# Skipping empty expert tails, shorter expert loops, padding and weight loads in another order: attention and two mixture-of-experts layers on one core

## The diff under test

Four parts. (1) The plan gets the row TAIL (1 where an expert has a tail). PE loads the eight values into registers and computes the w1 halves and the w2 part of a tail only under `If(tails[e] > 0)`; under `If(tails[e] < 1)` it writes zeros with a few bf16 matmuls instead (`nothing_for`) and gives the same signals. (2) The plan gets BIG_PAIRS, the number of pairs with a full tile, and every engine's loop over pairs ends there instead of at 4. (3) Only the regions of experts 0 and 1 are padded ahead of the first row loads. The other six follow: on SP behind `load_tails(1)`, on ACT directly. (4) ACT issues the layer 2 tail weights of expert 0 before the last double tile of layer 1 and those of expert 1 behind it. Those of expert 2 move to SP in layer 2, ahead of `load_tails(2)`.

```
-            with eng.Fori(0, E // 2) as pair:
+            pairs = eng.value_load(plan[m][0:1, BIG_PAIRS, 0:1], min_val=1, max_val=E // 2)
+            with eng.Fori(0, pairs) as pair:
...
-                pad_regions(sp, m, 0)
+                pad_region(sp, m, 0, padded_first[m])
...
-                sp.wait_ge(padded[m], 16 * E)
+                sp.wait_ge(padded_first[m], 16 * SUB)
...
                 load_tails(1)
+                for e in range(SUB, E, 2):
+                    pad_region(sp, m, e, padded[m])
                 if m == 0:
                     for e in (3, 4):
                         load_tail_w1(sp, m, e)
                         load_tail_w2(sp, m, e)
+                else:
+                    load_tail_w1(sp, m, 2)
+                    load_tail_w2(sp, m, 2)
+                sp.wait_ge(padded[m], 16 * (E - SUB))
                 load_tails(2)
...
+                    if m == 0 and n == TP:
+                        act.wait_ge(L.tile_done, n)
+                        load_tail_w1(act, 1, 0)
+                        load_tail_w2(act, 1, 0)
...
                 if m == 0:
-                    act.wait_ge(L.tile_done, TP + 1)
-                    for e in range(3):
-                        load_tail_w1(act, 1, e)
-                        load_tail_w2(act, 1, e)
+                    act.wait_ge(L.tail_half_done, TP)
+                    load_tail_w1(act, 1, 1)
+                    load_tail_w2(act, 1, 1)
...
+                V.tensor_scalar(plan[m][:, TAIL, :], padded_counts[:, :], P, P.bit_length() - 1, op0=ALU.bitwise_and,
+                                op1=ALU.logical_shift_right)
...
+                tails = [pe.value_load(plan[m][0:1, TAIL, e:e + 1], min_val=0, max_val=1) for e in range(E)]
...
+                def nothing_for(dst, signal):
+                    for at in range(0, dst.shape[1], P):
+                        last = T.matmul(dst[:, at:at + P], ones_b[:, :], before[:, :], start=True, stop=True)
+                    last.then_inc(signal, 1)
...
+                        for half in range(2):
+                            with pe.If(tails[e] > 0):
+                                tail_w1_half(n, s, half)
+                            with pe.If(tails[e] < 1):
+                                nothing_for(tail_h_ps(s, half), L.tail_h_done)
...
+                        with pe.If(tails[e] > 0):
+                            tail_w2_sub(n, s)
+                        with pe.If(tails[e] < 1):
+                            pe.wait_ge(L.tail_h_ready, 2 * SUB * (n - 1) + 2 * s + 2)
+                            nothing_for(y_ps[:, s * C:(s + 1) * C], L.tile_done if s == SUB - 1 else L.tail_half_done)
```

More of the change, by code:

```diff
@@ L191, in build @@
         order_i = sb("order_i", [P, E], I32)
-        PAD_ROW, TAIL_ROW, TILES, EXPERT = 0, 1, 2, 3
-        plan = [sb(f"plan_{m}", [P, 4, E], I32) for m in range(2)]
+        is_big = sb("is_big", [P, E])
+        big_count = sb("big_count", [P, 1])
+        big_i = sb("big_i", [P, 1], I32)
+        PAD_ROW, TAIL_ROW, TILES, EXPERT, TAIL, BIG_PAIRS = 0, 1, 2, 3, 4, 5
+        plan = [sb(f"plan_{m}", [P, 6, E], I32) for m in range(2)]
         ps = ctx.enter_context(nc.psum_tensor("ps", [P, 8, 512], F32))
@@ L266, in build @@
         plan_ready = sem("plan_ready")
+        padded_first = [sem(f"padded_first{m}") for m in range(2)]
         padded = [sem(f"padded{m}") for m in range(2)]
@@ L398, in each_tile, with pad_region @@
                             behind(pair, par, first)
[L400 to L405, removed]
+        def pad_region(eng, m, e, signal):
+            row = eng.value_load(plan[m][0:1, PAD_ROW, e:e + 1], min_val=e * CAP, max_val=e * CAP + TOK)
+            dst = xbuf[m][bass.ds(row, PADROWS), :]
+            eng.dma_start(dst.rearrange("(p s) r -> p (s r)", s=SUB), pad_rows[:, :, :].rearrange("p s r -> p (s r)")).then_inc(signal, 16)
         @block.sync
@@ L777, in _ @@
                 act.wait_ge(plan_ready, m + 1)
-                pad_regions(act, m, 1)
+                pad_region(act, m, 1, padded_first[m])
+                for e in range(SUB + 1, E, 2):
+                    pad_region(act, m, e, padded[m])
                 take_tail_xT(L, 1)
@@ L1075, in make_plan @@
                 V.tensor_scalar(plan[m][:, TILES, :], order_i[:, :], E.bit_length() - 1, None, op0=ALU.logical_shift_right)
-                V.tensor_scalar(plan[m][:, EXPERT, :], order_i[:, :], E - 1, E - 1, op0=ALU.bitwise_and,
-                                op1=ALU.bitwise_xor).then_inc(order_ready, 1)
+                V.tensor_scalar(plan[m][:, EXPERT, :], order_i[:, :], E - 1, E - 1, op0=ALU.bitwise_and, op1=ALU.bitwise_xor)
+                V.tensor_scalar(is_big[:, :], full_f[:, :], 0.5, None, op0=ALU.is_gt)
+                dve.drain()
+                V.tensor_reduce(big_count[:, :], is_big[:, :], axis=AX, op=ALU.add)
+                dve.drain()
+                V.tensor_scalar(big_i[:, :], big_count[:, :], 1.0, None, op0=ALU.add)
+                dve.drain()
+                V.tensor_scalar(plan[m][:, BIG_PAIRS, 0:1], big_i[:, :], 1, None, op0=ALU.logical_shift_right).then_inc(order_ready, 1)
             def take_tail_tags(L, n):
@@ L1362, in _, with tail_w1_half, tail_w2_sub @@
                 if m:
-                    pe.wait_ge(layers[0].xT_ready, pe.snap(tile) + 1)
+                    hold(pe, layers[0].xT_ready, pe.snap(tile) + 1)
+                tails = [pe.value_load(plan[m][0:1, TAIL, e:e + 1], min_val=0, max_val=1) for e in range(E)]
                 transpose_x(L, 1)
+                def tail_w1_half(n, s, half):
+                    i = TAIL_SLOT[m][SUB * (n - 1) + s]
+                    for c in range(4 * half, 4 * half + 4):
+                        for d in range(CC):
+                            last = T.matmul(tail_h_ps(s, half)[:, c % 4 * P:(c % 4 + 1) * P], tail_w1[i][:, d, c * P:(c + 1) * P],
+                                            xT_t[:, d, s * P:(s + 1) * P], start=d == 0, stop=d == CC - 1)
+                    last.then_inc(L.tail_h_done, 1)
+                def tail_w2_sub(n, s):
+                    i = TAIL_SLOT[m][SUB * (n - 1) + s]
+                    for c in range(FC):
+                        if c % 4 == 0:
+                            pe.wait_ge(L.tail_h_ready, 2 * SUB * (n - 1) + 2 * s + c // 4 + 1)
+                        last = T.matmul(y_ps[:, s * C:(s + 1) * C], h_t[:, s, c, :], tail_w2[i][:, c, :], start=c == 0, stop=c == FC - 1)
+                    last.then_inc(L.tile_done if s == SUB - 1 else L.tail_half_done, 1)
+                def nothing_for(dst, signal):
+                    for at in range(0, dst.shape[1], P):
+                        last = T.matmul(dst[:, at:at + P], ones_b[:, :], before[:, :], start=True, stop=True)
+                    last.then_inc(signal, 1)
                 for n in range(1, TP + 1):
@@ L1369, in _ @@
                         e = SUB * (n - 1) + s
[L1370 to L1378, removed]
+                        pe.wait_ge(tail_w1_in[TAIL_SLOT[m][e]], tail_uses(m, e))
+                        for half in range(2):
[3 more added lines that the diff above has]
+                                nothing_for(tail_h_ps(s, half), L.tail_h_done)
+                            if m == 0 and s == 0 and half == 0:
                                 transpose_y(n)
-                            if m == 0 and s == 1 and c == 2:
+                            if m == 0 and s == 1 and half == 0:
                                 y_logits(n)
@@ L1385, in _ @@
                         e = SUB * (n - 1) + s
[L1386 to L1394, removed]
+                        pe.wait_ge(tail_w2_in[TAIL_SLOT[m][e]], tail_uses(m, e))
+                        with pe.If(tails[e] > 0):
[3 more added lines that the diff above has]
+                            nothing_for(y_ps[:, s * C:(s + 1) * C], L.tile_done if s == SUB - 1 else L.tail_half_done)
+                        if m == 0 and s == 0:
+                            y_rank(n)
                 def before_expert(pair, par, n):
```

## The program it belongs to

```
def _moe2_ref(x, w_gate, w_output_gate, w1, w2):      # layer 2; layer 1 differs in its gate
    logits = x @ w_gate
    e_idx = np.argmax(logits, axis=1)
    ...
    for e in range(E):                                # E = 8, D = 256, F = 1024
        mask = e_idx == e
        h = np.maximum(x[mask] @ w1[e], 0.0)
        out[mask] = gate_w[mask, None] * eom[mask, e, None] * (h @ w2[e])
```

## Baseline

| | before |
|---|---|
| time, median of 3 runs | 1416.68 us (1415.48 to 1416.76) |
| time of the profiled execution | 1416.54 us |
| its span, first to last instruction | 1414.8 us |
| PE busy, share of the span | 1290.4 us, 91% |
| DVE, ACT, POOL busy | 51%, 36%, 24% |
| moved by DMA | 143.76 MB |

### Profiler output for the unedited kernel

The page is one execution under the profiler, slowest core; times in us unless marked ns, Lnnn a source line. Parts: engine busy times, 40 slices in busy tenths (PEclk is TensorE's granted clock), DMA queues, the critical chain, the costliest instruction groups (busy, mean ns, idle before and its releaser), DMA issues.

```text
span 1414.8 us, 29407 instructions
## 1 busy us (share of the span) xinstructions
PE 1290.4 (91%) x10288; PEld 1262.1 (89%) x10289; DVE 717.7 (51%) x2496; ACT 503.9 (36%) x1184; POOL 342.6 (24%) x475
## 2 busy tenths in 40 slices
PE   8979752987999999999999993999999999999996
PEld 6869752977999999999999992999999999999996
DVE  5458780234656655666566562144444445444453
ACT  6548760223333332433323330233333333333332
POOL 1002774122121121221221211132222222222223
PEclk9989985998999999999999995999999999999998
DMA  8645646755111111211111114931111113111112
GB/s 322 236 162 201 212 174 219 254 194 173 34 46 40 36 46 38 98 42 34 46 42 35 46 31 143 355 121 45 45 44 44 45 45 103 45 45 45 45 55 77
DMA packets 78863, 143.76 MB, mean 102 GB/s; under 512 B 8900, under 2 KB 57679, under 8 KB 77808
## 3 DMA queue, kind: packets, MB, share of 16 engines
q1 hardware_dynamic: 48800, 84.29, 18.4%
q0 software_dynamic: 12288, 31.74, 6.3%
q10 hardware_dynamic: 17744, 27.36, 5.6%
HBM read 107.31 MB, written 38.57 MB: 103 GB/s over the span
## 4 chain that ended last, share of the span: by engine, by line
PE 76%; issue 2%; ACTq 2%; DMA 1%; DVE 1%; ACT 1%; POOL 1%; SPq 1%; DVEq 0%; POOLq 0%
PE ps L1422 31%; PE ps L1406 31%; PE ps L1391 4%; PE ps L1374 3%; PE ps L1334 3%; PE ps L1348 3%; PE ps L1341 1%; DMA x_in<-dispatched 1%; POOL dispatched L578 1%; ACT w_hi L706 1%; DVE w_lo L952 0%; ACTq L372 0%; ACTq L362 0%; DMA dispatched<-pad_rows 0%; ACTq L363 0%
## 5 line engine op out<-in xcount | busy, mean ns | idle before, releaser
L845 ACT ACTIVATE h_hi<-ps 128x256 fp32r<-128x256 f32 x624 | 238.9, 385 | 605.6 <-PE ps L1406 605.6
L1406 PE MATMUL ps<-xT_hi,w_hi 128*128 128x256 f32 x1248 | 357.9, 287 | 18.4 <-DVE h_lo L1200 17.2
L1422 PE MATMUL ps<-w_hi,h_hi 128*128 128x256 f32 x1248 | 362.3, 290 | 0.0
L1200 DVE SCALAR_TENSOR_TENSOR h_lo<-ps,h_hi 128x256 fp32r<-128x256 f32 x624 | 263.9, 424 | 184.3 <-ACT h_hi L845 175.7
L1422 PE MATMUL ps<-w_lo,h_hi 128*128 128x256 f32 x1248 | 352.6, 283 | 0.0
L1422 PE MATMUL ps<-w_hi,h_lo 128*128 128x256 f32 x1248 | 352.6, 283 | 0.0
L1406 PE MATMUL ps<-xT_hi,w_lo 128*128 128x256 f32 x1248 | 349.5, 280 | 0.0
L1406 PE MATMUL ps<-xT_lo,w_hi 128*128 128x256 f32 x1248 | 349.3, 280 | 0.0
L1406 PEld LDWEIGHTS ps<-xT_hi,w_hi 128*128 128x128 f32 x1248 | 235.8, 189 | 19.7 <-DVE h_lo L1200 18.3
L1422 PEld LDWEIGHTS ps<-w_lo,h_hi 128*128 128x128 f32 x1248 | 238.7, 191 | 0.0
L1422 PEld LDWEIGHTS ps<-w_hi,h_lo 128*128 128x128 f32 x1248 | 238.5, 191 | 0.0
(11 more groups left out here) (207 smaller groups left out, 1736.6 us busy)
## 6 DMA issues: line engine op xcount, KB each, us to landing
x_in<-dispatched SPq DMA_DIRECT2D x80, 264.0 KB, 2.7
raw<-in_moe_w_dram ACTq DMA_DIRECT2D x18, 1024.0 KB, 8.2
arena<-in_moe_w_dram SPq DMA_DIRECT2D x14, 1024.0 KB, 9.4
arena<-in_q_dram SPq DMA_DIRECT2D x14, 640.0 KB, 5.0
arena<-in_k_dram SPq DMA_DIRECT2D x14, 640.0 KB, 6.7
v_sb<-in_moe_w_dram SPq DMA_DIRECT2D x8, 1024.0 KB, 9.5
v_sb<-in_v_dram SPq DMA_DIRECT2D x4, 1280.0 KB, 6.6
v_sb<-in_v_dram SPq DMA_DIRECT2D x4, 1152.0 KB
```

The source lines that it names most:

```text
L845: nc.scalar.activation(h_hi[:, c, :], h_ps(c, SUB * P), ACT.Relu).then_inc(h_hi_ready[c], 1)
L1200: V.scalar_tensor_tensor(h_lo[:, c, :], h_ps(c, SUB * P), 0.0, h_hi[:, c, :], op0=ALU.max, op1=ALU.subtract).then_inc(h_ready[c], 1)
L1406: last = T.matmul(h_ps(c, SUB * P), w1_halves[w][:, par, d, c * P:(c + 1) * P], x_halves[x][:, d, :], start=(d == 0 and at == 0), stop=(d ...
L1422: last = T.matmul(y_ps[:, s * C:(s + 1) * C], h_halves[h][:, c, s * P:(s + 1) * P], w2_halves[w][:, par, c, :], start=(c == 0 and at == 0) ...
```

## Timing with the edit

The edit saved 1.3% of the run time.

The changed kernel takes 1400.6 us (median of four runs, 1398.05 to 1402.33), the kernel before 1416.72 us beside it: ratio 0.987, 95% interval 0.984 to 0.991. The forecast was 1393, range 1384 to 1405. The profiled execution took 1398.05 us, the fastest of the four, with a span of 1396.3 us against 1414.8.

A forecast was written before the change was run, and what follows sets the result against it. PE, busy 91% of the span, was taken to bound the kernel, leaving gains only where it stands still or is slowed. Terms 3.8 - 16.4 - 5.4 - 4.7 - 0.7 = -23.4 us from 1416.54 gave 1393, range 1384 to 1405.

The forecast's parts named there:

- The forecast case: Whole kernel: all terms (a) to (f) come out as summed, 1393 us; chance 0.65.
- (e): Tail stage of layer 2: two tails fewer, but double tile 2's rows and expert 3's w2 late; -0.7 us.
- (a): First double tile of layer 1: rows late behind pads and weights, PE waits and restarts at half clock; +3.8 us.
- (b): From tails to full tiles of layer 1: ACT issues two weight transfers, not six, and PE keeps its clock; -16.4 us.
- The rival in which the handover waits for data: Handoff of (b): DMA engines are full, ACT's issue stalls again, only 1.6 to 8 us gained; chance 0.14.
- (c): Loop ends after layer 1's last tile: PE skips experts without a tile and keeps its clock; -5.4 us.
- (d): Between the layers, plan to PE's restart: two pads instead of eight ahead of the rows; -4.7 us.
- (f): PE's branches in the full tails: covered by the sequencer's lead, 0 us; 18 us without that cover.

The follow-up runs named there:

- e4: Kernel before with only the weight transfer order changed (ACT issues two instead of six, expert 2's go to SP in layer 2): 1402.88 us, ratio 0.9899.
- e12: Changed kernel with layer 2's expert 2 tail weights (2 MB) issued by SP behind its last row load of layer 1: 1396.79 us, ratio 0.9846.
- e10: Changed kernel with VectorE's layer 2 loop back at a constant four pairs, without its register load: 1398.70 us, ratio 0.986.
- e8: Changed kernel with TAIL set to 1 for every expert, so all branches stay but every tail is computed: 1409.58 us, ratio 0.9938.
- e9: Changed kernel without the skipping code, all tails computed and no branches: 1408.89 us, ratio 0.9935.
- e3: Kernel before with only the pads changed, two regions padded first and the rest behind the first row loads: 1421.71 us, ratio 1.003.
- e5: Changed kernel with double tile 2's rows loaded ahead of the tail weights on SP's queue in both layers: 1402.04 us, ratio 0.9886.
- e6: Changed kernel with ACT issuing layer 2's first two full-tile experts' weights (4 MB) one double tile later: 1400.64 us, ratio 0.9872.
- e14: Changed kernel with e10's and e12's edits, rows first in layer 1, and ACT's first two experts issued one at a time, a double tile apart: 1387.69 us, ratio 0.978.
- e1: Kernel before with only the skipping of empty tails by TensorE under branches: 1417.31 us, ratio 1.000.

## Review

### Why the prediction was right, and where not

The forecast case came about, and no rival's mechanism showed. But the terms did not all come out. The median was 7.6 us above the forecast. The stretches of the table give 7.2 of it: (e) came out 5.2 us and the handover of layer 2 2.6 us above the forecast, the others together 0.6 us below. The small misses partly cancel, the two large ones do not.

**(a)** Right in kind. PE waited 7.57 us (forecast 6.7) and restarted at half clock. The stretch grew by 2.7 us, not 3.8: the rows landed at 253.74, 16.9 us after the tails' start, for the 17.4 that 256.5 meant, and what PE had left took 7.0 us, not 7.55.

**(b)** Right, -15.4 for -16.4. No issue stalled, and the slow clock went with the stop. The restart took 4.35 us and not 3.6. e4 shows that this part alone carries 14 us. The rival in which the handover waits for data did not come about. The Trainium skill's sentence on starting transfers from several engines ("DMA: Bandwidth & Descriptors", section "Issuing engines are not separate DMA queues") had been weighed against rows 3 with the right result for layer 1: moving the issues elsewhere was worth what the stalls cost, far more than four short issues. The same section says that all transfers run on the same 16 DMA engines, whoever starts them. The trace agrees: from 864 to 866 us, with transfers of SP and ACT under way, their share is 1.09 at 350 GB/s.

**(c), (d)** -4.8 and -4.2 for -5.4 and -4.7. In (c) "keeps its clock" was wrong: PE stood still for 1.83 us and not 1, and the granted clock fell behind it, from 1.00 at 834 to 835 us to 0.75 at 835 to 837 and 0.50 after. So the logits took 1.50 us and not 1.0. In (d) the scatter landed 3.7 us after its start, where I had taken a pad's shortest, 2.7.

**(e)** This step failed in size: +4.5 for -0.7. The first double tile ended at S+24.6 for the forecast 23.1, the second at S+37.7 for 32.5, and the last two took 29.0 us as forecast. So nearly all of the miss of 5.2 stands at the end of the second. The rows landed at S+18.1, not S+15.4: SP issued them only at S+4.2 to S+5.3, behind three pads, 2 MB of weights and a wait for the pads to land, and they were under way for 12.8 us beside those weights and ACT's 4 MB. That alone made the first double tile 1.5 us longer. The larger miss was behind it. I had expert 3's w2 at S+29 by dividing bytes by the rate. But SP issues in order, and w2 stands behind double tile 3's rows, which can be loaded only when PE has transposed double tile 2's. So it was issued 22.4 us after S, 4.3 us behind PE's late restart, and landed at S+32.1; PE stopped a second time, for 3.0 us, and ran 16 matmuls in 5.40 us for 3.46. These 3.1 and 1.9 us make up the miss; the 1.5 of the first double tile would have gone into the wait for w2. A late row load delays what is queued behind it too, and I had counted only one of the two. e12 confirms the cause of both: with the 2 MB taken out, PE has rows and w2 5 to 7 us sooner and the stage is 4.2 us shorter.

**The handover of layer 2**, +2.6 us, was no term at all. I had costed the register loads of the loop edit at nothing, since their wait hid them, and looked only at PE's and at `order_ready`. DVE's own register load stands between the tails and its part of w2's split, where nothing hides it. In e10, without it, the handover is back at 3.15 us.

**(f)** Right: e8 and e9 differ by 0.7 us. Neither gaps between blocks nor fetch stalls showed.

What the sum did not say at all: the parts depend on each other. Skipping is worth nothing on its own and 8 us in the change; the pads alone cost 4 to 5 us. Layer 2's stage, 62.2 us before, shows how two of them combine when no tail is skipped: 61.7 us with the 2 MB of weights (e4), 64.8 with the pads (e3), 70.6 with both (e9). The terms hold only with the others in place, as each was worked out.

### What to carry to other kernels

When a stage is short and its transfers are queued in order, follow each queue item by item and ask what is behind the late one; a division of bytes by rate gives only a lower bound. Move transfers to where nobody waits for the DMA engines. An issue can stall when much is already under way, on whichever queue comes last, so keep large transfers apart on an engine that also computes; no limit in megabytes held in all stages here. And cost every register load on the engine on which it stands: 0.7 us in the wrong place cost 2.6.

### What the runs showed of the hardware

Issuing a 1 MB transfer took 0.4 to 0.7 us of ACT's queue for the first two in a row and 1.5 to 4 us for the third and fourth in e5's layer 1 and e6's layer 2, while two pairs 9 us apart took 0.38 to 0.61 each (e14). It is not the count on one queue: four in a row took 0.38 to 0.79 us each in the kernel before, at 261 us, with the DMA engines' share at 0.00 in the two microseconds ahead of them. In e5's layer 2 ACT's four took 0.39 to 0.74 us, and SP's third and sixth 1 MB issues 5.05 and 8.82 us.

VectorE's 128x512 subtraction took 0.65 us alone and 1.19 us on average beside GpSimd's.

What a stop costs in clock does not follow from its length alone. Behind a stop of 7.57 us (after) PE took 7.0 us from its restart to the end of the double tile; the same work at full clock took 4.3 (e5). Behind one of 3.00 us 16 matmuls took 5.40 us, and 6.27 behind one of 4.99 (e12); behind one of 2.66 (e6) they took 3.71, with the granted clock at 1.00. The fall can also come after the restart. In e12, behind a stop of 3.52 us, the clock was still 0.91 over the transposes, which took 0.66 us, and then 0.50, so that the next 16 matmuls took 5.35 us. In e1, behind one of 2.24 us, it stayed at 1.00. The windows of e12 and of e1 (us, busy time of the engines, then granted clock, DMA share, GB/s):

```profile
863.50:865.00 1.50, 1.50 (x6) 1.23 (x5) 0.17 (x1) 0.55 (x1) 0.00 (x0) 0.50 1.03 409
```

```profile
885.56:887.00 1.44, 1.44 (x10) 1.23 (x11) 0.05 (x1) 0.60 (x1) 0.00 (x0) 1.00 1.07 388
```
